# The third column tile of w2 as 64 high beside 64 low columns with a folded accumulator, and a 128-row matmul for the search's flags, in an attention and mixture-of-experts kernel

### Which function is being tuned?

```
h = np.maximum(x[mask] @ w1[e], 0.0)     # 320 -> 1024
out[mask] = h @ w2[e]                    # 1024 -> 320
```

### Which lines change?

Three edits.

1. The third tile of w2. Columns 256 to 319 of `w2_hi` hold the high part, and columns 320 to 383 now the low part of the same 64 columns (written by DVE in place of ACT's repeated copy); `w2_lo` is only 256 wide. In `down`, m = 2 is one matmul of all 128 columns against h_hi, which gives high*high in rows 0 to 63 of acc[2] and low*high in rows 64 to 127, and one of 64 columns against h_lo, into rows 0 to 63. The two halves are then folded: ACT copies each half of acc[2] to the other half of a buffer (`x2_turn`, which is a_sb[1]), DVE adds acc[2] and the buffer (`x2_sum`, which is ab[1]), ACT rounds the sum to x2_hi, DVE subtracts to x2_lo.
2. The order within `pair`. The mixed matmuls of psA and psB now stand behind the first six of psA and the first six of psB, for every g, and the wait for the third part of x2 stands ahead of them.
3. The flags. `full` has 128 rows, zeroed once by POOL at the end of the attention stage, and `spread` contracts over all 128 of them.

```
-    w2_lo = [sb(f"w2_lo{n}", [P, FQ, DM + 64], F32R) for n in range(Q)]
+    w2_lo = [sb(f"w2_lo{n}", [P, FQ, 2 * P], F32R) for n in range(Q)]
...
+    x2_turn, x2_sum = a_sb[1], ab[1]
...
-    full = sb("full", [E, 15], BF16)
+    full = fixed["full"]
...
             steps = [(j, w(j), x[:, j, :]) for j in range(2) for w, x in ((hi, x_hi), (lo, x_hi), (hi, x_lo))]
-            steps += [(2, mixed, x_hi[:, 2, :]), (2, mixed, x_lo[:, 2, :])]
+            if mixed is not None:
+                steps += [(2, mixed, x_hi[:, 2, :]), (2, mixed, x_lo[:, 2, :])]
...
+                if m < 2:
+                    for j, (w, x) in enumerate(((w2_hi, h_hi), (w2_lo, h_hi), (w2_hi, h_lo))):
...
+                else:
+                    low = lambda: pe.matmul(acc[m][0:HALF, 0:CAP], w2_hi[q][:, f % FQ, 2 * P:DM], h_lo[n][:, :], start=False, stop=False)
+                    if f == FT - 1:
+                        low()
+                    last = pe.matmul(acc[m][:, 0:CAP], w2_hi[q][:, f % FQ, c], h_hi[n][:, :], start=(f == 0), stop=(f == FT - 1))
+                    if f < FT - 1:
+                        last = low()
...
+            if g == 0:
+                pe.wait_ge(sm["x2_ready"], 3 * k + 3)
+            for ps, w in ((psA, wa), (psB, wb)):
+                for x in (x2_hi, x2_lo):
+                    last = pe.matmul(ps[g % 2][:, 0:CAP], w[:, 2, c], x[:, 2, :], start=False, stop=(x is x2_lo))
             last.then_inc(sm["ab_mm"], 1)
...
-            pe.matmul(psF, ones[0:E, :], full[:, :], start=True, stop=True).then_inc(sm["spread"], 1)
+            pe.matmul(psF, ones[:, :], full[:, :], start=True, stop=True).then_inc(sm["spread"], 1)
...
-            act.copy(w2_hi[q][:, :, DM:], w2_raw[n][:, :, DM - 64:]).then_inc(sm["w_hi_done"], 1)
...
-            for m in range(3):
+            for m in range(2):
                 act.wait_ge(sm["x2_mm"], 3 * k + m + 1)
                 act.copy(x2_hi[:, m, :], acc[m][:, 0:CAP]).then_inc(sm["x2_hi_ready"], 1)
+            act.wait_ge(sm["x2_mm"], 3 * k + 3)
+            act.copy(x2_turn[0:HALF, :], acc[2][HALF:P, 0:CAP]).then_inc(sm["x2_turned"], 1)
+            act.copy(x2_turn[HALF:P, :], acc[2][0:HALF, 0:CAP]).then_inc(sm["x2_turned"], 1)
+            act.wait_ge(sm["x2_folded"], k + 1)
+            act.copy(x2_hi[:, 2, :], x2_sum[:, :]).then_inc(sm["x2_hi_ready"], 1)
...
-            dve.tensor_tensor(w2_lo[q][:, :, 0:DM], w2_raw[n][:, :, :], f32(w2_hi[q][:, :, 0:DM]), ALU.subtract
+            dve.tensor_tensor(w2_lo[q][:, :, :], w2_raw[n][:, :, 0:2 * P], f32(w2_hi[q][:, :, 0:2 * P]), ALU.subtract
                               ).then_inc(sm["w_lo_done"], 1)
             dve.wait_ge(sm["w_lo_done"], 3 * (k * Q + q) + 3)
-            dve.tensor_tensor(w2_lo[q][:, :, DM:], w2_raw[n][:, :, DM - 64:], f32(w2_hi[q][:, :, DM:]), ALU.subtract
+            dve.tensor_tensor(w2_hi[q][:, :, DM:], w2_raw[n][:, :, 2 * P:DM], f32(w2_hi[q][:, :, 2 * P:DM]), ALU.subtract
                               ).then_inc(sm["w_split"], 1)
...
-            for m in range(3):
+            for m in range(2):
                 dve.wait_ge(sm["x2_hi_ready"], 3 * k + m + 1)
                 dve.tensor_tensor(x2_lo[:, m, :], acc[m][:, 0:CAP], f32(x2_hi[:, m, :]), ALU.subtract).then_inc(sm["x2_ready"], 1)
+            dve.wait_ge(sm["x2_turned"], 2 * k + 2)
+            dve.tensor_tensor(x2_sum[:, :], acc[2][:, 0:CAP], x2_turn[:, :], ALU.add).then_inc(sm["x2_folded"], 1)
+            dve.wait_ge(sm["x2_hi_ready"], 3 * k + 3)
+            dve.tensor_tensor(x2_lo[:, 2, :], x2_sum[:, :], f32(x2_hi[:, 2, :]), ALU.subtract).then_inc(sm["x2_ready"], 1)
             if search:
                 is_full(p, FT - 1)
```

More of the change, by code:

```diff
@@ L81, in search_tensors @@
         "sel": sb("sel", [P, TILES]), "was_full": sb("was_full", [P, E]),
-        "own": sb("own", [GI, GJ]), "fold": sb("fold", [GI, 16], F32R),
+        "full": sb("full", [P, 15], BF16), "own": sb("own", [GI, GJ]), "fold": sb("fold", [GI, 16], F32R),
     }
@@ L312, in _ @@
         pool.iota(place_i, [[-16, GJ], [-1, 16]], base=0, channel_multiplier=1).then_inc(sm["made"], 1)
-        pool.wait_ge(sm["made"], 10)
+        pool.memset(fixed["full"][:, :], 0.0).then_inc(sm["made"], 1)
+        pool.wait_ge(sm["made"], 11)
         pool.affine_select(out=fixed["onward"][:, :], in_=fixed["ones"][:, :], compare_op=ALU.is_ge, fill=0.0, base=0,
@@ L621, in _ @@
         also, step = ct.also, ct.step
-        dve.wait_ge(sm["made"], 11)
+        dve.wait_ge(sm["made"], 12)
         also(dve.tensor_copy(fixed["rown"][:, :], rowi))
@@ L805, in experts @@
     wo_hi_done wo_split made counted spread given_ready given_sum v_step cmp_ready full_ready
-    wab_hi wab_lo member_ready ranked x2_mm out_mm slots_ready slots_mm expert_known grouped parts_ready""".split()
+    wab_hi wab_lo member_ready ranked x2_mm x2_turned x2_folded out_mm slots_ready slots_mm expert_known grouped parts_ready""".split()
     sm = {n: sem(n) for n in names}
@@ L885, in wide @@
             steps = [(j, w(j), x[:, j, :]) for j in range(2) for w, x in ((hi, x_hi), (lo, x_hi), (hi, x_lo))]
-            steps += [(2, mixed, x_hi[:, 2, :]), (2, mixed, x_lo[:, 2, :])]
+            if mixed is not None:
+                steps += [(2, mixed, x_hi[:, 2, :]), (2, mixed, x_lo[:, 2, :])]
             for n, (j, w, x) in enumerate(steps):
-                if arrival is not None and n in (0, 3, 6):
+                if arrival is not None and n in (0, 3):
                     pe.wait_ge(sm["x2_ready"], arrival + j + 1)
-                last = pe.matmul(ps, w, x, start=(n == 0), stop=(n == len(steps) - 1))
+                last = pe.matmul(ps, w, x, start=(n == 0), stop=(mixed is not None and n == len(steps) - 1))
                 if between is not None and n == 2:
@@ L912, in down @@
                 c = slice(m * P, (m + 1) * P)
-                for j, (w, x) in enumerate(((w2_hi, h_hi), (w2_lo, h_hi), (w2_hi, h_lo))):
-                    last = pe.matmul(acc[m][:, 0:CAP], w[q][:, f % FQ, c], x[n][:, :],
-                                     start=(f == 0 and j == 0), stop=(f == FT - 1 and j == 2))
+                if m < 2:
+                    for j, (w, x) in enumerate(((w2_hi, h_hi), (w2_lo, h_hi), (w2_hi, h_lo))):
+                        last = pe.matmul(acc[m][:, 0:CAP], w[q][:, f % FQ, c], x[n][:, :],
+                                         start=(f == 0 and j == 0), stop=(f == FT - 1 and j == 2))
+                else:
[5 more added lines that the diff above has]
+                        last = low()
                 if f == FT - 1:
@@ L928, in pair @@
             for ps, w, between in ((psA, wa, between_a), (psB, wb, between_b)):
-                last = wide(ps[g % 2][:, 0:CAP], lambda j: w[:, j, c], lambda j: w[:, 3 + j, c], w[:, 2, c], x2_hi, x2_lo,
-                            3 * k if g == 0 and w is wa else None, between)
+                wide(ps[g % 2][:, 0:CAP], lambda j: w[:, j, c], lambda j: w[:, 3 + j, c], None, x2_hi, x2_lo,
+                     3 * k if g == 0 and w is wa else None, between)
+            if g == 0:
[3 more added lines that the diff above has]
+                    last = pe.matmul(ps[g % 2][:, 0:CAP], w[:, 2, c], x[:, 2, :], start=False, stop=(x is x2_lo))
             last.then_inc(sm["ab_mm"], 1)
@@ L1199, in is_full @@
             dve.wait_ge(sm["counted"], p * ROUNDS + r + 1)
-            dve.tensor_scalar(full[:, :], psN[0:E, :], CAP - 0.5, float(DIGITS[r][1]), ALU.is_ge, ALU.mult
+            dve.tensor_scalar(full[0:E, :], psN[0:E, :], CAP - 0.5, float(DIGITS[r][1]), ALU.is_ge, ALU.mult
                               ).then_inc(sm["full_ready"], 1)
@@ L1306, in low_parts @@
             n = q % 2
-            dve.wait_ge(sm["w_hi_done"], 3 * (k * Q + q) + 3)
+            dve.wait_ge(sm["w_hi_done"], 2 * (k * Q + q) + 2)
             dve.tensor_tensor(w1_lo[q][:, :, :], w1_raw[n][:, 0:2, :], f32(w1_hi[q][:, 0:2, :]), ALU.subtract
```

### What does the profiler show before the change?

One profiled execution on the slowest core, in us unless ns is written; L12 is line 12 of the kernel. 1 busy time (PEld: TensorE's weight loads), 2 busy tenths in 40 slices (PEclk: granted clock), 3 DMA queues, 4 the chain that ended last, 5 costly groups with the idle time before them and its releaser, 6 DMA issues.

```text
span 906.8 us, 16625 instructions
## 1 busy us (share of the span) xinstructions
PE 809.9 (89%) x5858; PEld 749.8 (83%) x5858; DVE 609.1 (67%) x1768; ACT 286.7 (32%) x538; POOL 147.4 (16%) x185
## 2 busy tenths in 40 slices
PE   0999999325799999989999999999999999999995
PEld 0899999224689988988898899889978999999995
DVE  7788888887567866785678568766866683374221
ACT  4444442302233412341234124322522352243221
POOL 6556665001000110020011001100110011011001
PEclk9999999656899999999999999999999999999998
DMA  3866668012202200230032004101300230050000
GB/s 112 251 204 208 209 208 266 13 44 78 73 22 86 87 23 1 65 101 7 0 100 72 0 0 132 39 1 41 108 22 0 64 85 22 1 148 25 1 1 22
DMA packets 51624, 66.63 MB, mean 73 GB/s; under 512 B 6376, under 2 KB 42232, under 8 KB 51576
## 3 DMA queue, kind: packets, MB, share of 16 engines
q1 hardware_dynamic: 37352, 50.31, 18.2%
q0 software_dynamic: 2368, 7.88, 3.1%
q10 hardware_dynamic: 11856, 7.87, 2.9%
HBM read 57.88 MB, written 8.16 MB: 73 GB/s over the span
## 4 chain that ended last, share of the span: by engine, by line
PE 51%; DVE 23%; ACT 4%; issue 3%; POOL 1%; DMA 0%; DVEq 0%
PE psA L891 20%; PE acc L914 11%; PE psB L891 10%; PE acc L941 7%; DVE at_slot L1288 3%; DVE ab L1387 2%; DVE w_lo L1312 2%; DVE ab_lo L1391 2%; ACT ab_hi L1114 2%; DVE w_lo L1308 2%; DVE cmp L1150 1%; DVE w_hi L1310 1%; PE psT L972 1%; PE psT L953 1%; DVE x_lo L1338 1%
## 5 line engine op out<-in xcount | busy, mean ns | idle before, releaser
L891 PE MATMUL psA<-x_hi,wa 128*128 128x384 f32 x480 | 136.1, 348 | 0.5 <-DVE x_lo L1412 0.4
L891 PE MATMUL psB<-x_hi,wb 128*128 128x384 f32 x480 | 131.8, 339 | 0.0
L856 POOL DMA_INDIRECT xg<-xs_dram,idx_g x24 | 25.6, 1068 | 500.7 <-DVE idx_g L1302 495.8
L1123 ACT COPY a_sb<-psA 128x384 f32<-128x384 f32 x96 | 46.1, 480 | 174.8 <-PE psB L891 174.8
L891 PE MATMUL psA<-x_lo,wa 128*128 128x384 f32 x288 | 96.7, 336 | 0.0
L891 PE MATMUL psB<-x_lo,wb 128*128 128x384 f32 x288 | 96.5, 335 | 0.0
L941 PE MATMUL acc<-wo_hi,ab_hi 128*128 128x320 f32 x288 | 92.9, 323 | 1.0 <-DVE ab_lo L1391 1.0
L1387 DVE TENSOR_TENSOR ab<-a_sb,psB 128x384 f32<-128x384 f32 x96 | 52.9, 551 | 58.3 <-ACT a_sb L1123 57.3
L941 PE MATMUL acc<-wo_lo,ab_hi 128*128 128x320 f32 x288 | 88.8, 308 | 0.0
L1391 DVE TENSOR_TENSOR ab_lo<-ab,ab_hi 128x384 fp32r<-128x384 f32 x96 | 53.6, 558 | 52.4 <-ACT ab_hi L1114 48.1
L941 PE MATMUL acc<-wo_hi,ab_lo 128*128 128x320 f32 x288 | 88.7, 308 | 0.0
(11 more groups left out here) (236 smaller groups left out, 1715.9 us busy)
## 6 DMA issues: line engine op xcount, KB each, us to landing
w_raw<-in_w_dram SPq DMA_DIRECT2D x32, 320.0 KB, 3.1
w_raw<-in_w_dram SPq DMA_DIRECT2D x32, 256.0 KB, 3.0
toks<-in_tok_dram SPq DMA_DIRECT2D x24, 324.0 KB, 3.7
qks<-in_qk_dram SPq DMA_DIRECT2D x48, 160.0 KB
w_raw<-in_w_dram SPq DMA_DIRECT2D x64, 64.0 KB, 2.7
gate<-in_tok_dram SPq DMA_DIRECT2D x6, 640.0 KB, 5.5
xs_dram<-y ACTq DMA_DIRECT2D x24, 160.0 KB, 3.9
qst<-in_qk_dram ACTq DMA_DIRECT2D x48, 60.0 KB
```

The source lines that it names most:

```text
L856: pool.indirect_dma_start(out=xg[:, t, 0:DM], out_offset=None, in_=xrows, in_offset=bass.IndirectOffsetOnAxis(ap=idx_g[:, t:t + 1], axis=0 ...
L891: last = pe.matmul(ps, w, x, start=(n == 0), stop=(n == len(steps) - 1))
L1123: act.copy(a_sb[g % 2][:, :], psA[g % 2][:, 0:CAP]).then_inc(sm["a_copied"], 1)
```

### How long did it take before?

| | us |
|---|---|
| median of 3 runs | 904.58 (903.98 to 910.34) |
| the profiled execution | 908.56 |
| its span (first to last instruction) | 906.8 |
| PE busy | 809.9 |
| DVE busy | 609.1 |
| ACT busy | 286.7 |

### Faster or slower?

The kernel now needs 1.2% less time.

The changed kernel takes 895.46 us (894.25 to 897.39) where the kernel before took 906.12 beside it: a ratio of 0.9879, 95% interval 0.9835 to 0.9922. In a later batch of runs it was 897.28 against 907.65, ratio 0.9878 (0.9847 to 0.9908). It is faster by 1.2%, about 11 us; the forecast was 16.3.

A forecast was written before the change was run, and what follows sets the result against it. PE was taken to bound most of a search turn, DVE a 35.5 us stretch. -9.7 - 9.2 - 3.4 + 6.0 = -16.3 us on 904.58 gave 888.3; own range 882 to 894, 8 in 10 range 882 to 900.

The forecast's parts named there:

- two rivals: 64 output columns pay as 8 rows do: 899.2 us, 10%; spread's 0.30 isn't the rows: 897.5 us, 11%.
- Part 1: In down, the third tile takes two matmuls instead of three: 56 x 0.174 = 9.7 us off PE's path.
- Part 2: Spread with 128 rows saves 0.17 us each, nine in each of six search turns: 9.2 us.
- the order in pair: Moving mixed matmuls behind both sixes for g > 0 changes no count and no release: 0 us.
- Part 3: DVE's low-part instruction shrinks from 640 to 512 elements at the turn transitions: 24 x 0.143 = 3.4 us saved.
- Part 4: The fold where a turn's halves meet delays pair 1: 0.86 us per search turn, 0.4 in turns 6 and 7; 6.0 lost.
- the clock as near full: PE's granted clock is near full in every slice after the attention stage and first search; no term in the sum.
- halves cost ACT: Rival on the fold: turned halves cost ACT less than 0.50 us each, or DVE slips in earlier; 884 us, 8%.
- 64 columns cost no more than 128: Rival in down denied this: 64 output columns pay 0.17 us each as 8 rows do; 899.2 us, 10%.
- the 0.30 was the rows: Rival on spread denied this: the 128-row tile changes nothing, 9.2 us back; 897.5 us, 11%.
- the kernel is not slower: Rival in down: each 64-column matmul also blocks the next one's weight load, 0.34 us each; 910.1 us, 6%.

The follow-up runs named there:

- 128 columns against h_lo: Changed kernel, but the third tile's matmul against h_lo takes all 128 columns instead of 64: 896.45 us, ratio 0.9858.
- spread alone: Kernel before with only the 128-row zeroed flags tile and spread contracting over all its rows; down, fold and pair order as before: 900.94 us, ratio 0.9911.
- old spread: Changed kernel, but spread contracts over 8 rows as before: 905.49 us, ratio 0.9968.
- Mixed inline: Changed kernel, but mixed matmuls stand behind both sixes for g = 0 only, and where they stood before for g > 0: 894.11 us, ratio 0.9823.
- flags first: Changed kernel, but DVE's is_full(7) stands ahead of the wait for the turned halves instead of behind the fold: 893.56 us, ratio 0.9822.

### Why was the prediction right, and where it was too high?

The direction and every part's sign came out, and no rival did. The size came out too large: 16.3 us off the 906.12 measured beside the changed kernel would be 889.8, and it took 895.46. That is inside the range for 8 in 10 (882 to 900), but 1.5 us above the forecast's own range (882 to 894), and the wide range reaches there only because it took in two rivals of which neither came true. That the number lies inside it is in this part luck.

By its steps, each against the traces from the first Relu on:

- **Part 1, 0.174 us for each matmul, and 64 columns at the price of 128: right.** In turns 6 and 7, without a search, the first half (from its first Relu to its last, with six downs in between) is 1.04 us shorter, 6 x 0.174. "128 columns against h_lo" shows that the 64 neither cost nor save. The rule of the Trainium skill that was weighed against the edit ("TensorEngine Tiling (Array Packing)", Tiling Modes, Key Properties: a change of the tiling mode drains the engine) would have had each of the 64 pay; each starts 0.168 to 0.178 us behind the one ahead, and making all of them 128 wide won nothing back. For rows the traces fit it: 0.17 us for each spread.
- **Part 2, 0.17 for each spread: right for each, one size of the sum was wrong.** First halves of turns 1 to 5 became 2.1 us shorter, as six downs and six spreads give (2.06), with a little of part 3 (widening the low parts gave back 0.09 there). But the three spreads at g = 0 to 2 brought 0.30 us a turn from pair 0's to pair 4's copy, where 0.51 stood in the sum. In "spread alone", with the old order, they brought 0.55, so it is the order that took the rest.
- **The step that failed was the order in pair:** "changes no count and no release ... 0". It left releases alone, but `count` hangs behind the third matmul with w_b, and with the mixed matmuls of psA moved behind that point it comes two matmuls, 0.35 us, earlier behind the pair before it. The spread between them gave another 0.17. Together that is 0.52, more than the 0.46 us that lay between compare and count, while DVE's way to the compare stayed at 3.39: hence the wait shown above, which with the weights loaded behind it costs 4.67 - 4.56 = 0.11 us for each of counts 9 and 10. Neither is enough alone: with the new order and the old spread ("old spread"), and with the old order and the new spread ("spread alone"), nothing is lost here. "Mixed inline" takes the wait away and gives 1.2 to 1.3 us back.
- **Part 3 was too large.** It had all four low parts of a turn on the path, 3.4 us. L1332 fell to 695 ns and not to 685, which is 0.2 us of it. The rest is cover: widening them again cost 1.3 to 1.8 us in five turns instead of 2.9. From the copy of pair 4 to the next turn's first count, turn 2 gained 0.39 us and not 0.57. Which of the four parts is covered was not tried by itself.
- **Part 4, 0.86 us for a search turn: right to the hundredth** (4.23 - 3.37), and by the mechanism named: spread 7 behind the flags behind the fold, its wait the 0.90 us of the timeline, and "flags first" took it away. Counted from pair 0's first matmul, the copies, the addition and the spread stand within 0.03 us of the times forecast. For turns 6 and 7 the price was 0.4, though its own two times, 848.9 and 848.6, give 0.3. From the last Relu to pair 0's copy they lost 0.37 and 0.38, with one saved matmul of 0.17 in the same stretch, so 0.55: in turn 7 the first mixed matmul starts 0.41 us behind its slot, and the next one 0.28 behind it instead of 0.17.
- **Not in the sum: turn 0.** Its first half fell by 3.4 to 3.9 us, for 2.1 from parts 1 and 2. Beside fewer instructions it ran at a higher granted clock, 0.83 instead of 0.80. The prediction read the clock as near full in every slice behind the first search; but the 8 in the earlier trace rows (slice 11, 227 to 249 us) lies on this half, so there was a term to be asked after.
- **The sum.** Each stretch with what the forecast had in it and what it gained (mean of the three traces of the kernel before, less the two of the changed one), in us:

| stretch, over all turns | forecast | measured |
|---|---|---|
| first to last Relu (48 downs, 36 spreads) | 14.5 | 16.6 and 16.0 |
| last Relu to pair 0's copy (8 downs, the fold) | -4.6 | -4.9 and -4.9 |
| pair 0's to pair 4's copy (18 spreads) | 3.1 | 1.5 and 1.6 |
| pair 4's copy to the next first Relu, or the end (low parts) | 3.4 | 1.2 and 1.8 |
| together | 16.3 | 14.4 and 14.5 |

So the overestimates, 1.4 to 1.5 us at the pairs, 1.7 to 2.2 at the low parts and 0.3 for the fold in turns 6 and 7, were in part made up by 1.5 to 2.1 in the first halves, nearly all of it turn 0's clock, which the forecast had not reckoned with. In turns 6 and 7 the third stretch is 0.03 to 0.10 us longer in every kernel but the one before; why stays open.

The medians of the timed runs show 11 us of these 14.4. The first interval (0.9835 to 0.9922 of 906.12) reaches 15 us, that of the later batch ends at 14. What the rest is stays open, as only traces can be cut at turn 0; but the three traces of the kernel before come from executions of 908.6, 910.8 and 910.4 us, above its medians of 906.12 and 907.65, and its fastest runs took 904. If the section of these fast runs is 590 us as in every trace, they are shorter ahead of turn 1, at the start or by turn 0's clock, than any trace shows. So 14.4 is what the traces give, and 11 is what a user of the kernel gets.

None of the rivals came true: halves cost ACT 0.48 and 0.47 us, as full copies do, 64 columns cost no more than 128, the 0.30 was the rows, and the kernel is not slower.

### What carries over to other kernels?

When a matmul is moved past a point where other work is hung into PE's order, count the distance of that work from its producer again: here two matmuls of shift and a cheaper spread made a wait out of 0.46 us of slack. When a longer chain is put on an engine with a queue, look at what small, already possible work stands behind it and let it pass first; one instruction moved ahead of the fold was worth 2.8 to 3.3 us behind turn 0, where the third tile, its fold, the low parts and the order had brought 3.9 net. And a matmul of a few rows among full ones can be worth padding with zeros to 128 rows: from 8 rows it gave 0.17 us each here; other numbers of rows were not tried.

### What did the runs show of the hardware that was not expected?

The first half of turn 0 has three waits of 2.4 to 2.5 us each for the low parts, and it runs at a granted clock that differs between kernels and came back the same in each trace of one kernel (0.80 three times before, 0.83 twice changed). Windows of that half in the kernel before, the changed kernel and "spread alone" (us, then busy time of PE, PEld, DVE, ACT and POOL, the granted clock, DMA share, GB/s):

```profile
218.85:256.01 37.16, 29.62 (x142) 25.07 (x142) 20.06 (x59) 8.85 (x17) 0.00 (x0) 0.80 0.14 47
```

```profile
220.80:254.07 33.27, 26.09 (x136) 22.16 (x136) 19.57 (x59) 8.37 (x14) 0.00 (x0) 0.83 0.16 52
```

```profile
223.56:255.50 31.94, 24.35 (x142) 21.10 (x142) 20.08 (x59) 8.91 (x17) 0.00 (x0) 0.93 0.17 54
```

"Spread alone" has all of the old kernel's w2 matmuls and is yet 5.2 us shorter here, at 0.93. The clock's two levels are 1.2 and 2.4 GHz, so less time was spent at the lower one. Beside the first microsecond of the half, the lower level was granted in these windows; again before, changed, "spread alone":

```profile
226.60:229.90 3.30, 3.30 (x14) 2.99 (x14) 1.15 (x4) 2.03 (x4) 0.00 (x0) 0.50 0.83 262
236.90:240.20 3.30, 3.30 (x14) 2.69 (x13) 0.86 (x3) 0.89 (x2) 0.00 (x0) 0.50 0.00 0
247.10:253.80 6.70, 6.08 (x21) 5.32 (x22) 2.35 (x8) 1.37 (x2) 0.00 (x0) 0.50 0.01 2
```

```profile
235.50:238.70 3.20, 3.14 (x10) 2.84 (x11) 0.86 (x4) 0.00 (x0) 0.00 (x0) 0.50 0.00 0
245.70:252.30 6.60, 6.10 (x22) 5.19 (x23) 2.24 (x8) 1.37 (x2) 0.00 (x0) 0.50 0.01 2
```

```profile
248.60:251.90 3.30, 3.03 (x10) 2.73 (x11) 1.08 (x4) 0.00 (x0) 0.00 (x0) 0.50 0.02 5
```

That is 13.3, 9.8 and 3.3 us at 1.2 GHz. An estimate from these: 10.0 us less at the lower level can be worth at most half, 5.0, and "spread alone" is 4.2 us shorter than its six spreads explain; 3.5 us less can be worth 1.7, and the changed kernel has 1.3 to 1.9 over its 2.06. So the clock's size fits. Each of these stretches lies close to the end of one of the three waits, which end at 224.95, 236.32 and 247.72 before, at 226.60, 235.56 and 246.20 in the changed kernel and at 229.78, 239.22 and 248.87 in "spread alone". But not every wait has one: the first does not in the changed kernel, and the first two do not in "spread alone". No experiment moved the waits, so what decides it stays open.

A copy of 64 partitions by 384 columns took ACT 0.48 and 0.47 us, like one of 128 by 384 (L1143, 480 ns), although it moved the data to the other half of the partitions.
